# Values on four 64x64 quarters of TensorE, scores in three PSUM banks

**Profiler page.** How to read it: one execution, slowest core, us unless ns; L and a number is a source line. 1 busy time by engine, 2 the same in 40 slices (tenths; PEclk the granted TensorE clock), 3 DMA queues, 4 the chain that set the end, 5 groups by cost and what they waited for, 6 DMA issues and landing times.

```text
span 632.1 us, 13002 instructions
## 1 busy us (share of the span) xinstructions
PE 621.8 (98%) x5236; PEld 560.4 (89%) x5236; DVE 439.2 (69%) x878; ACT 314.5 (50%) x595; POOL 245.5 (39%) x202
## 2 busy tenths in 40 slices
PE   7999999999999999999999999999999999999997
PEld 7867767677767789999999999999999999999997
DVE  4788888888888466734433343349999988888886
ACT  3677776777778634212111033345555645445552
POOL 3876877878779479600000026755100000000000
PEclk9999999999999999999999999999999999999999
DMA  6834426334321024400000003321000100001001
GB/s 201 252 105 146 107 84 188 78 114 135 90 81 68 34 101 181 153 2 2 1 0 1 1 29 111 128 114 53 2 1 1 51 1 1 2 1 51 0 2 50
DMA packets 16365, 42.97 MB, mean 68 GB/s; under 512 B 1841, under 2 KB 3377, under 8 KB 16305
## 3 DMA queue, kind: packets, MB, share of 16 engines
q1 hardware_dynamic: 16304, 42.15, 20.7%
HBM read 31.52 MB, written 2.36 MB: 54 GB/s over the span
## 4 chain that ended last, share of the span: by engine, by line
PE 91%; DVE 5%; DMA 1%; issue 1%; POOL 1%; ACT 1%; SPq 0%; DVEq 0%; POOLq 0%; ACTq 0%
PE ps L761 30%; PE ps L790 28%; PE ps L738 13%; PE ps L704 11%; PE ps L720 8%; DVE numer L608 1%; DMA q_first<-in_q_dram 1%; PE ps L668 1%; DVE numer L606 1%; DVE expo L624 1%; DVE denom L621 1%; DVE g_lo L614 1%; DVE numer L627 0%; DVE g_raw L630 0%; DVE x_lo L636 0%
## 5 line engine op out<-in xcount | busy, mean ns | idle before, releaser
L761 PE MATMUL ps<-x_hi,w_st 128*128 128x384 f32 x768 | 213.3, 339 | 0.0
L790 PE MATMUL ps<-g_hi,w_st 128*128 128x384 f32 x768 | 210.6, 335 | 1.8 <-DVE x_lo L636 1.2
L348 POOL TENSOR_TENSOR w_st<-w_raw,w_st 128x512 fp32r<-128x512 f32 x64 | 89.6, 1426 | 141.5 <-ACT w_st L428 141.5
L790 PEld LDWEIGHTS ps<-g_hi,w_st 128*128 128x128 f32 x768 | 140.0, 188 | 2.7 <-issue 1.5
L761 PEld LDWEIGHTS ps<-x_hi,w_st 128*128 128x128 f32 x768 | 140.5, 188 | 0.9 <-issue 0.7
L761 PE MATMUL ps<-x_lo,w_st 128*128 128x384 f32 x384 | 129.9, 338 | 0.0
L790 PE MATMUL ps<-g_lo,w_st 128*128 128x384 f32 x384 | 128.6, 335 | 0.0
L342 POOL TENSOR_SCALAR prob<-prob,recip 128x1152 f32<-128x1152 f32 x72 | 88.6, 1231 | 43.5 <-DVE recip L557 42.6
L539 DVE TENSOR_SCALAR_CACHE_REDUCE prob<-ps 128x1152 f32<-128x1152 f32 x72 | 97.7, 1357 | 8.8 <-PE ps L704 8.3
L587 DVE TENSOR_TENSOR g_raw<-ps,g_raw 128x384 f32<-128x384 f32 x48 | 26.6, 554 | 102.6 <-ACT g_raw L452 102.6
L398 ACT ACTIVATE prob<-prob,negmax 128x1152 f32<-128x1152 f32 x72 | 91.4, 1270 | 5.1 <-DVE prob L539 5.1
(11 more groups left out here) (52 smaller groups left out, 578.6 us busy)
## 6 DMA issues: line engine op xcount, KB each, us to landing
w_raw<-in_w_dram SPq DMA_DIRECT2D x32, 512.0 KB, 3.5
q_st<-q_raw SPq DMA_DIRECT2D x28, 288.0 KB, 5.0
k_raw<-in_k_dram SPq DMA_DIRECT2D x16, 288.0 KB, 3.2
v_all<-in_v_dram SPq DMA_DIRECT2D x16, 288.0 KB, 4.0
q_raw<-in_q_dram SPq DMA_DIRECT2D x7, 576.0 KB, 3.6
out_dram<-y_out SPq DMA_DIRECT2D x12, 192.0 KB, 2.0
q_raw<-in_q_dram SPq DMA_DIRECT2D x2, 288.0 KB, 4.6
q_first<-in_q_dram SPq DMA_DIRECT2D x2, 288.0 KB, 6.3
```

The costliest lines, as they stand in the source:

```text
L348: pool.tensor_tensor(w_slot(1, u % NF, c.start, c.stop), w_raw[:, u % NR, c], w_slot(0, u % NF, c.start, c.stop).bitcast(F32), ALU.subtrac ...
L761: last = pe.matmul(up_bank(u), w_slot(a, ft, kt * P, kt * P + P), (x_hi, x_lo)[b][:, kt, tokens(bk)], start=(kt == 0 and n == 0), stop=(kt ...
L790: last = pe.matmul(down_bank(dt), w_slot(a, ft, DM + dt * P, DM + dt * P + P), (g_hi, g_lo)[b][:, u % NG, :], start=(ft == 0 and n == 0), ...
```

**Starting point.**

| what | before |
|---|---|
| median of three runs | 634.36 us |
| profiled execution, its own time | 633.87 us |
| its span | 632.1 us |
| TensorE busy | 621.8 us (98%) |
| VectorE busy | 439.2 us (69%) |
| ScalarE busy | 314.5 us (50%) |
| GpSimd busy | 245.5 us (39%) |
| chain that ended last, values (L738) | 13% of the span |
| chain that ended last, scores (L704) | 11% |
| chain that ended last, transposes (L720) | 8% |

**Task.**

```python
q_pool = q.reshape(B, H, S // 2, 2, D).mean(axis=3)      # B=2, H=8, S=1152, D=64
scores = scale * np.matmul(q_pool, k.transpose(0, 1, 3, 2))
scores = scores - np.max(scores, axis=-1, keepdims=True)
attn = np.exp(scores)
attn = attn / (np.sum(attn, axis=-1, keepdims=True) + 1e-09)
x = np.matmul(attn, v)                                   # to (1152, 512)
h = x @ w_in;  x = np.maximum(0.01 * h, h) @ w_out       # 512 -> 2048 -> 512
h = x @ w_in2; sp = softplus(h)
return (h * np.tanh(sp)) @ w_out2
```

**Patch.** The values' matmuls, which had 128 rows and 64 columns of the array each, are split in two of 64 rows. The upper rows accumulate in bank 6 and the lower rows in bank 7; VectorE copies bank 6 and then adds bank 7. The scores of a tile lie in three banks of 384 columns instead of four of 288: each half has a bank of its own, and both share bank 2 with 192 columns each, the second half first, with a semaphore between the two. The ninth key tile's transposes go to bank 3. The first unit of the MLP that uses bank 3 is moved behind the last of their copies, and the first three begin a step later. The keys are reordered on the host to fit the banks.

```diff
+        def score_turns(terms):
+            wide, narrow = slice(0, WIDE), slice(WIDE, HK)
+            left = [[(0, i, 0, wide, wide) for i in range(terms)] +
+                    [(0, i, 2, slice(0, HK - WIDE), narrow) for i in range(terms)],
+                    [(1, i, 2, slice(HK - WIDE, WIDE), narrow) for i in range(terms)] +
+                    [(1, i, 1, wide, wide) for i in range(terms)]]
+            done, order = [0, 0], []
+            while left[0] or left[1]:
+                half = 0 if left[0] and (done[0] <= done[1] or not left[1]) else 1
+                order.append(left[half].pop(0))
+                done[half] += order[-1][4].stop - order[-1][4].start
+            return order
...
         def ninth_bank():
-            return ps[:, 6, 0:P]
+            return ps[:, 3, 0:P]
...
-                dve.tensor_copy(x_sum[:, n % 2, queries], ps[:, 7, 0:GQ]).then_inc(x_added, 1)
+                x = x_sum[:, n % 2, queries]
+                dve.tensor_copy(x, ps[:, 6, 0:GQ]).then_inc(x_half, 1)
+                dve.wait_ge(x_half, g + 1)
+                dve.tensor_tensor(x, x, ps[:, 7, 0:GQ], ALU.add).then_inc(x_added, 1)
...
-                for piece in range(2):
-                    c = piece * PIECE
-                    todo = [(hh, col, a, b) for hh, col in heads for a, b in PARTS]
-                    for i, (hh, col, a, b) in enumerate(todo):
-                        for half in range(2):
-                            r = slice(half * D, half * D + D)
-                            last = pe.matmul(ps[:, 2 * half + piece, 0:PIECE], q_st[r, n % 2, a, col:col + P],
-                                             k_st[r, n % 2, hh, b, c:c + PIECE], start=(i == 0), stop=(i == len(todo) - 1))
+                todo = [(hh, col, a, b) for hh, col in heads for a, b in PARTS]
+                for half, i, bank, to, keys in score_turns(len(todo)):
+                    hh, col, a, b = todo[i]
+                    r = slice(half * D, half * D + D)
+                    if (half, i, bank) == (0, 0, 2):
+                        pe.wait_ge(narrow_done, tile + 1)
+                    last = pe.matmul(ps[:, bank, to], q_st[r, n % 2, a, col:col + P], k_st[r, n % 2, hh, b, keys],
+                                     start=(i == 0), stop=(i == len(todo) - 1))
+                    if (half, i, bank) == (1, len(todo) - 1, 2):
+                        last.then_inc(narrow_done, 1)
...
-                    for hh in range(2):
-                        last = pe.matmul(ps[hh * D:hh * D + D, 7, 0:GQ], v_all[:, (2 * n + hh) % 4, kt, :],
-                                         pT[:, kt, g % 2, hh, :], start=(kt == 0), stop=(kt == KT - 1))
+                    for half in range(2):
+                        r = slice(half * D, half * D + D)
+                        for hh in range(2):
+                            last = pe.matmul(ps[hh * D:hh * D + D, 6 + half, 0:GQ], v_all[r, (2 * n + hh) % 4, kt, :],
+                                             pT[r, kt, g % 2, hh, :], start=(kt == 0), stop=(kt == KT - 1))
...
-                if step >= STEPS - LAG:
-                    up(step - STEPS + LAG)
+                if step >= STEPS - LAG + 1:
+                    up(step - STEPS + LAG - 1)
+                if step == STEPS - 1:
+                    pe.wait_ge(last_copied, 2 * TILES)
+                    up(LAG - 1)
...
+    k = k[:, :, _np.r_[0:384, 768:960, 384:768, 960:1152]]
```

More of the change, by code:

```diff
@@ L32, in attention_two_mlps @@
     KT = S // P
-    PIECE = HK // 2
+    WIDE = 2 * HK // 3
     PT = 9
@@ L55, in attention_two_mlps @@
     UNITS = 2 * NM
-    assert NPAIR == 8 and KT == 9 and PIECE == 288 and NF == 16 and NB == 3 and FW == 2 * DM
+    assert NPAIR == 8 and KT == 9 and WIDE == 384 and NF == 16 and NB == 3 and FW == 2 * DM
     with ExitStack() as whole:
@@ L114, in attention_two_mlps @@
         p_filled, first_copied, last_copied = sem("p_filled"), sem("first_copied"), sem("last_copied")
-        pv_done, x_added, ninth_begun = sem("pv_done"), sem("x_added"), sem("ninth_begun")
+        pv_done, x_half, x_added, ninth_begun, narrow_done = [
+            sem(name) for name in ("pv_done", "x_half", "x_added", "ninth_begun", "narrow_done")]
         x_hi_done, x_lo_done = sem("x_hi_done"), sem("x_lo_done")
@@ L127, in score_banks @@
         def score_banks():
-            return ps[:, 0:4, 0:PIECE]
+            return ps[:, 0:3, 0:WIDE]
         PLACE = {0: (0, 0, 0), 1: (0, 0, P), 2: (0, 1, 0), 3: (0, 1, P),
@@ L538, in row_max @@
                     dve.wait_ge(p_filled, tile - NS + 1)
-                dve.tensor_scalar(prob[:, s, :].rearrange("p (c n) -> p c n", c=4), score_banks(), -QSCALE, None,
+                dve.tensor_scalar(prob[:, s, :].rearrange("p (c n) -> p c n", c=3), score_banks(), -QSCALE, None,
                                   ALU.mult, ALU.min, accum_out=negmax[:, s:s + 1]).then_inc(max_done, 1)
```

**Estimate beforehand.** TensorE was taken to set the pace in attention. 634.4 - 5.0 (values' fixed cost) + 0.7 (scores' turns and wait) + 2.4 (late row maxima) was given as 631.7 us, 8 in 10 between 623 and 641.

**After the run.**

| what | before | after |
|---|---|---|
| median time | 634.36 us | 646.93 us |
| profiled execution, its span | 632.1 us | 645.2 us |
| TensorE busy | 621.8 us | 634.4 us |
| VectorE busy | 439.2 us | 460.7 us |
| first matmul of the second MLP matrix (start) | 233.58 us | 246.68 us |

What follows compares the result with a forecast made beforehand.

Steps and rivals of the forecast that it cites:

- Scores keep their cost: In attention, a tile's scores keep their columns, 0.86 us a tile.
- the turns and the wait: In the attention scores, uneven turns and the wait inside them may cost up to 0.01 us each, 0.7 us in sum.
- The fixed 0.14 us of a values call: In attention's values calls, read as the 64-to-128-row switch; half won back, 0.07 us in about 72 steps, 5.0 us gain.
- VectorE's add: At each head pair's end, adding two banks makes the row maximum about 0.3 us late, eight times: 2.4 us.
- The strongest way to the other side: In attention, the 64x128 to 64x64 switch costs as much; four weight loads add 0.05 us a step; with late maxima 641 us.

**Why the prediction was wrong.**

Forecast were 631.7 us and a gain; measured were 646.93 us for 634.36 us. (The forecast's own terms, 634.4 - 5.0 + 0.7 + 2.4, add up to 632.5 us; the slip of 0.8 us changes nothing below.) The main cause is the new scores: in 64 of the 72 tiles they take 0.185 us longer, 0.13 us of it because one half of the array waits for the other. With the scores' three banks alone put into the old kernel it became 1.0180 times as long (1.0161 to 1.0200), about 11.4 us of the 13 us lost; with the values on quarters alone it became 1.0027 times as long, about 1.7 us.

In what follows a half is 64 rows of the array, wide matmuls have 384 columns and narrow ones 192, and times of scores are from a tile's first scores matmul to the next call's first. Of nine tiles eight hold queries of one head (single-head), and one, mixed, holds queries of two and has twice the matmuls.

- **Scores keep their cost, and the turns and the wait cost at most 0.7 us in all.** This is the step that failed. A single-head tile's scores went from 0.982 to 1.167 us and a mixed one's from 1.770 to 1.907 us: 64 x 0.185 + 8 x 0.137 = 12.9 us in place of 0.7 us. The columns did stay; the time of a call is not their sum.
- **The larger part is the wait between the two halves of the array.** The first half's narrow products wait until the second half's are done. The load of the weights behind the wait is held too: in one tile the second half's last narrow product ended at 152.758 us, the held load began at 152.854 us, and the first half's next result came 241 ns after the one before; in the kernel without the wait it comes 89 ns after. By the starts, the next matmul begins 173 ns behind the last wide one where nothing waits; the held load began 221 ns behind it, 48 ns later than that, and the result came 152 ns later. With four banks, so that no half waits, the same uneven scores took 1.04 us a tile, and the kernel was 3.9 us slower than before instead of 11.4 us. With only the wait put back, banks still apart, a tile took 1.17 us again. So the wait costs 0.13 us in 64 tiles, 8.3 us by the calls, 7.5 us by the times. The mixed tiles, which come to it late enough, pay nothing (1.92 us without it, 1.91 us with it).
- **The smaller part is that narrow matmuls are not cheap in proportion.** In one half of the array they follow each other at 111 ns with 192 columns, whose streaming takes 80 ns at an estimated column a cycle, and at 113 ns with 128 columns (53 ns); even pieces of 288 columns, at 131 ns, lie above that floor. Uneven pieces so cost 0.055 us a single-head and 0.147 us a mixed tile: 64 x 0.055 + 8 x 0.147 = 4.7 us, and by the time of the kernel without the wait 3.9 us. With 64 instead of 128 columns of weights in each matmul the 111 ns fell to 90 ns, and a load's record from 189 to 133 ns. Behind a wide matmul, which leaves room for the next load, the first narrow one of the first half comes after 89 ns with 192 columns and 59 ns with 128, and only the ones behind it at 111 to 112 ns. So the floor is the load of the weights. The Trainium skill, page "TensorE: Matmul & The Clock Gate", section "LDWEIGHTS (loading the stationary operand)", gives a load P / 1.2 ns for P columns, from which the estimate is 107 ns for 128 and 53 ns for 64. The spacings of the scores agree (111 to 113 ns, and 90 ns, which is then set by the columns). The fp32 transposes of the same kernel do not: they load 128 columns too, and follow each other at 62 ns in one half; a load's record is 139 ns there.
- **The fixed 0.14 us of a values call is the price of changing from 64 to 128 rows, and half of it can be won.** This reading was wrong as well. On quarters, where every matmul of the step has 64 rows, a call of two key tiles takes 1.132 us for 1.122 us and of three 1.617 us for 1.607 us: a key tile costs 0.485 us as before, and the fixed part is 0.01 us larger. The expected gain of 5.0 us was a loss of 0.7 us. The Trainium skill's page "TensorEngine Tiling (Array Packing)", section "Key Properties", says that changing the tiling mode drains the engine. Going from 64x128 to 64x64 tiles would be such a change too, and the fixed part, which stayed, agrees with that. It is not shown: where the scores had 64 columns of weights, they began 27 ns behind the last transpose, which has 64 rows and 128 columns, without such a gap. What the fixed part consists of stays open.
- **VectorE's add makes the row maximum 0.3 us late at each pair's end, 2.4 us in all.** The mechanism was right, and about half the size: behind the values' copy the row maximum starts 0.15 us later than before. It cost TensorE time only where the scores are the old ones. With the values alone changed, TensorE lost 0.16 us more than before at six of the eight pair ends, 1.0 us in all. In the changed kernel the sum of the delays there is 0.42 us for 0.44 us before, likely because the longer scores give VectorE the time.
- **The strongest way to the other side** was that the change of tile shape costs as much on quarters, and that four weight loads delay each step by 0.05 us, 641 us. The first part fits the values' calls; in place of 0.05 us a values call lost 0.010 us. The weight loads did bind, but in the scores.

**What to carry to other kernels.**

A split of the same columns into wide and narrow matmuls is not free: look up, in the trace, the distance between matmuls of one half of the array at each width, and keep every piece above the distance that the weight load sets. A wait in TensorE's queue can cost more than the time until its semaphore, because the next weights are not loaded behind it: here it was over 48 ns after the half's next matmul could have begun, and cost 0.13 us a tile. Work of the same engine should stand between the two ends, as in the mixed tiles, where the wait cost nothing. Before a change that is to save a fixed cost, test with a small kernel that the cost goes with what is removed.

**What the runs showed of the hardware.**

- Matmuls in fp32r with 64 rows and 128 columns of weights follow a narrow one in the same half of the array at 111 to 113 ns, at 192 and 128 moving columns alike; with 64 columns of weights at 90 ns for 192 moving columns. Behind a matmul of 384 or 448 columns they come after 89 ns (192 columns) and 59 ns (128 columns).
- The load behind a semaphore wait of TensorE for its own earlier matmul began 96 ns after that matmul's modelled end (152.758 to 152.854 us; 67 to 103 ns in 64 tiles). The first result behind it came 241 ns after the one before in its half, without the wait 89 ns.
- Four fp32 quarters of 64x64 run at the pace of two tiles of 128x64: 0.485 us a key tile either way. Doubling the instructions cost 0.010 us a call.
